# One TensorE slot per attention unit: transposes, values and scores in the same step

### What does this kernel compute?

```python
scores = scale * np.matmul(q_c, k_c.transpose(0, 1, 2, 4, 3))
scores = scores - np.max(scores, axis=-1, keepdims=True)
attn = np.exp(scores)
attn = attn / (np.sum(attn, axis=-1, keepdims=True) + 1e-09)
out = np.matmul(attn, v_c)
...
h = x @ w_in
r = np.maximum(h, 0.0)
g = s * (r * r) + b
return (g @ w_out).astype(np.float32)
...
h = x @ w_in
sp = np.where(h > 20.0, h, np.log1p(np.exp(np.minimum(h, 20.0))))
g = h * np.tanh(sp)
return (g @ w_out).astype(np.float32)
```

### Which lines change?

Transposes of unit k, values of unit k-1 and scores of unit k+1 now stand in one slot after `up`. The transposes write the whole bank of `pre` that the next `up` will use (so they wait for its `relu`, and that `up` waits for ScalarE's copy out of it). A second buffer holds the probabilities of odd units. ScalarE's copy of the transposes moves ahead of `gate_hi`. The scores of the first two later units move from steps 2 and 5 to steps 1 and 3, and their transposes from steps 4 and 7 to 3 and 5.

```diff
-SCORES_STEP = {k: VALUES_STEP.get(k - 1, 2) for k in VALUES_STEP}
-TRANSPOSE_STEP = {k: SCORES_STEP[k] + 2 for k in VALUES_STEP}
+TRANSPOSE_STEP = {k: VALUES_STEP.get(k - 1, 3) for k in VALUES_STEP}
+SCORES_STEP = {k: TRANSPOSE_STEP.get(k - 1, 1) for k in VALUES_STEP}
...
+        probs_odd = sb("probs_odd", [P, 2, KD * CHUNK])
...
+        def probs_of(k, which):
+            return probs_odd[:, :, :] if k >= EARLY and k % 2 == 1 else sets[which]["probs"]
...
+        def transposed_at(k, which, a, b):
+            if k < EARLY:
+                return att_banks[which][:, a, 256 + b * P:256 + (b + 1) * P]
+            return pre[:, (TRANSPOSE_STEP[k] + 1) % 2, (2 * a + b) * P:(2 * a + b + 1) * P]
...
# att_scores
-                    pe.wait_ge(probs_t_done, k)
+                    pe.wait_ge(centred, k)
...
# att_transpose
-                banks = att_banks[which if k < EARLY else BANKS_LATER]
+                if k >= EARLY:
+                    pe.wait_ge(relu_done, TRANSPOSE_STEP[k])
                 for t in range(KD):
                     a, b = t // 2, t % 2
-                    last = nc.tensor.transpose(banks[:, a, 256 + b * P:256 + (b + 1) * P],
-                                               sets[which]["probs"][:, a, b * P:(b + 1) * P], ident[:, :])
+                    last = nc.tensor.transpose(transposed_at(k, which, a, b), probs_of(k, which)[:, a, b * P:(b + 1) * P], ident[:, :])
...
# up
+                if n - 1 in TRANSPOSE_AT:
+                    pe.wait_ge(probs_t_done, TRANSPOSE_AT[n - 1] + 1)
...
# TensorE's steps
+                    if step in TRANSPOSE_AT:
+                        att_transpose(TRANSPOSE_AT[step])
                     if step in VALUES_AT:
                         att_values(VALUES_AT[step])
-                    if step > 0 and step in SCORES_AT:
+                    if step in SCORES_AT:
                         att_scores(SCORES_AT[step])
                     if T == NT and f < LAG2:
                         if f < LAG1:
                             down(T - 1, KF + f - LAG1)
                     elif step >= lag:
                         down((step - lag) // KF, (step - lag) % KF)
-                    if step in TRANSPOSE_AT:
-                        att_transpose(TRANSPOSE_AT[step])
...
# ScalarE's steps
                     if f < KF - 1:
                         relu(T, f)
+                    if step in TRANSPOSE_AT:
+                        att_copy(TRANSPOSE_AT[step])
                     if step > 1:
                         gate_hi(step - 1)
...
                     if step in SOFTMAX_AT:
                         att_exp(SOFTMAX_AT[step])
-                    if step in TRANSPOSE_AT:
-                        att_copy(TRANSPOSE_AT[step])
...
# att_store
-                if k + 1 < NATT:
-                    dve.wait_ge(scores_ready, k + 2)
+                if k + 2 < NATT:
+                    dve.wait_ge(scores_ready, k + 3)
```

More of the change, by code:

```diff
@@ L51 @@
 for _k, _s in VALUES_STEP.items():
-    assert TRANSPOSE_STEP[_k] < _s
+    assert SCORES_STEP[_k] + 1 < TRANSPOSE_STEP[_k] < _s
 PIECE_ORDER = [("in", 0), ("in", 1)]
@@ L170, in scores_of, with transposed_all @@
             return att_banks[banks][:, :, 256:512].rearrange("p a (i n) -> p a i n", i=KD)
+        def transposed_at(k, which, a, b):
+            if k < EARLY:
+                return att_banks[which][:, a, 256 + b * P:256 + (b + 1) * P]
+            return pre[:, (TRANSPOSE_STEP[k] + 1) % 2, (2 * a + b) * P:(2 * a + b + 1) * P]
+        def transposed_all(k, which):
+            if k < EARLY:
+                return att_banks[which][:, :, 256:512]
+            return pre[:, (TRANSPOSE_STEP[k] + 1) % 2, :].rearrange("p (a n) -> p a n", a=2)
         ident_zero = sem("ident_zero")
@@ L312, in scale_early @@
             def scale_early(k, which):
-                probs = sets[which]["probs"].rearrange("p a (i n) -> p a i n", i=KD)
+                probs = probs_of(k, which).rearrange("p a (i n) -> p a i n", i=KD)
                 inv = row_inv_early[:, k, :].rearrange("p (a i) -> p a i", a=2)
@@ L362, in att_values @@
                 v = sets[which]["v"]
-                probs_t = sets[which]["probs"].rearrange("p a (b c n) -> p a b c n", b=2, c=2)
+                probs_t = probs_of(k, which).rearrange("p a (b c n) -> p a b c n", b=2, c=2)
                 o = values_of(which if k < EARLY else BANKS_LATER)
@@ L555, in att_exp @@
                 act.wait_ge(centred, k + 1)
-                probs = sets[which]["probs"]
+                probs = probs_of(k, which)
                 nc.scalar.activation(probs, probs, ACT.Exp, scale=SCALE).then_inc(exp_done, 1)
@@ L560, in att_copy @@
                 act.wait_ge(transposed, k + 1)
-                nc.scalar.activation(sets[which]["probs"], att_banks[which if k < EARLY else BANKS_LATER][:, :, 256:512],
+                nc.scalar.activation(probs_of(k, which), transposed_all(k, which),
                                      ACT.Copy).then_inc(probs_t_done, 1)
```

### What did one profiled run look like?

One profiled execution on the slowest core, in us unless ns is written; L12 is line 12 of the kernel. 1 busy time (PEld: TensorE's weight loads), 2 busy tenths in 40 slices (PEclk: granted clock), 3 DMA queues, 4 the chain that ended last, 5 costly groups with the idle time before them and its releaser, 6 DMA issues.

```text
span 837.5 us, 12387 instructions
## 1 busy us (share of the span) xinstructions
PE 831.4 (99%) x5097; PEld 701.4 (84%) x5097; DVE 541.1 (65%) x922; ACT 355.1 (42%) x619; POOL 6.2 (1%) x10
## 2 busy tenths in 40 slices
PE   8999999999999999999999999999999999999998
PEld 7788888888998888888888888888888888888897
DVE  6756654335546343345558888877887778777886
ACT  4534342223323222333454545544464446444554
POOL 2000000000000000000000000000000000000000
PEclk9999999999999999999999999999999999999999
DMA  9432211001111100012220000100010001000100
GB/s 340 177 117 87 101 38 38 8 32 38 40 39 38 38 14 1 1 47 86 94 76 1 26 25 1 51 1 0 1 51 0 1 1 39 12 2 1 50 2 27
DMA packets 16985, 36.45 MB, mean 44 GB/s; under 512 B 1696, under 2 KB 7584, under 8 KB 16928
## 3 DMA queue, kind: packets, MB, share of 16 engines
q1 hardware_dynamic: 16928, 35.66, 12.4%
HBM read 30.93 MB, written 4.72 MB: 43 GB/s over the span
## 4 chain that ended last, share of the span: by engine, by line
PE 98%; DVE 1%; ACT 0%; issue 0%; DVEq 0%; ACTq 0%
PE sums L437 16%; PE sums L439 16%; PE sums L438 16%; PE pre L417 16%; PE pre L419 15%; PE pre L418 15%; PE pre L370 1%; PE pre L340 1%; PE pre L352 1%; PE pre L469 1%; DVE acts L724 0%; DVE row_max L721 0%; PE pre L390 0%; PE pre L384 0%; PE pre L385 0%; PE sums L370 0%
## 5 line engine op out<-in xcount | busy, mean ns | idle before, releaser
L437 PE MATMUL sums<-g_hi,down_hi 128*128 128x512 f32 (+1 forms) x636 | 236.1, 371 | 0.7 <-DVE g_lo L788 0.7
L439 PE MATMUL sums<-g_hi,down_lo 128*128 128x512 f32 (+1 forms) x636 | 234.4, 369 | 0.0
L438 PE MATMUL sums<-g_lo,down_hi 128*128 128x512 f32 (+1 forms) x636 | 234.4, 369 | 0.0
L417 PE MATMUL pre<-x_hi,up_hi 128*128 128x512 f32 (+1 forms) x632 | 233.7, 370 | 0.1
L419 PE MATMUL pre<-x_hi,up_lo 128*128 128x512 f32 (+1 forms) x632 | 232.4, 368 | 0.0
L418 PE MATMUL pre<-x_lo,up_hi 128*128 128x512 f32 (+1 forms) x632 | 232.3, 368 | 0.0
L775 DVE SCALAR_TENSOR_TENSOR area<-area,s_col 128x512 f32<-128x512 f32 (+1 forms) x80 | 56.0, 700 | 196.3 <-ACT area L581 196.0
L581 ACT ACTIVATE area<-pre 128x512 f32<-128x512 f32 (+1 forms) x80 | 44.3, 554 | 231.3 <-PE pre L419 229.5
L437 PEld LDWEIGHTS sums<-g_hi,down_hi 128*128 128x128 f32 x636 | 119.9, 188 | 21.4 <-DVE g_lo L788 0.9
L439 PEld LDWEIGHTS sums<-g_hi,down_lo 128*128 128x128 f32 x636 | 119.9, 188 | 20.1
L438 PEld LDWEIGHTS sums<-g_lo,down_hi 128*128 128x128 f32 x636 | 119.9, 189 | 19.5
(11 more groups left out here) (85 smaller groups left out, 560.0 us busy)
## 6 DMA issues: line engine op xcount, KB each, us to landing
area<-qk_dram SPq DMA_DIRECT2D x16, 512.0 KB, 3.8
area<-w_in_dram SPq DMA_DIRECT2D x12, 512.0 KB, 3.5
area<-w_out_dram SPq DMA_DIRECT2D x10, 512.0 KB, 3.4
out_dram<-acts SPq DMA_DIRECT2D x16, 256.0 KB, 2.4
area<-v_dram SPq DMA_DIRECT2D x15, 256.0 KB, 4.0
acts<-w_out_dram SPq DMA_DIRECT2D x6, 512.0 KB, 4.6
acts<-w_in_dram SPq DMA_DIRECT2D x4, 512.0 KB, 5.2
acts<-qk_dram SPq DMA_DIRECT2D x2, 512.0 KB, 5.2
```

Of the source, the lines that this page charges most:

```text
L417: nc.tensor.matmul(y, w_hi, xh, start=d == 0, stop=False)
L437: nc.tensor.matmul(y, w_hi, gh, start=f == 0, stop=False)
L438: nc.tensor.matmul(y, w_hi, gl, start=False, stop=False)
L439: last = nc.tensor.matmul(y, w_lo, gh, start=False, stop=f == KF - 1)
```

### How fast was the old version?

| | |
|---|---|
| time, median of 3 | 839.24 us (839.21 to 839.29) |
| profiled execution, its span | 839.34 us, 837.5 us |
| TensorE busy | 831.4 us (99%) |
| VectorE, ScalarE busy | 541.1 us (65%), 355.1 us (42%) |
| chain that ended last | TensorE 98%, VectorE 1% |
| start to start of two 512-column matmuls in a row (59.66 and 59.89 us) | 0.23 us |
| slot with values and scores: last `up` start at 63.07, second `down` start at 64.82 us | 1.75 us |
| slot with scores alone (27.33, 28.61 us) | 1.28 us |
| VectorE from 24.77 us on: last idle time before the next 33.10 us | none |
| TensorE's longest wait for another engine, first at its start, second in the last steps | 1.5 us, 0.7 us |

### What was expected?

The prediction took TensorE to bound the kernel. From 839.24 us it added 0.2 for the slots and 1.6 for waits at the first steps, giving about 841.0 us, range 838.4 to 842.3.

### Did it help?

| | before | after |
|---|---|---|
| time, median of 18 runs each | 839.42 us | 840.88 us |
| lowest and highest run | 839.18 and 839.67 us | 840.64 and 841.74 us |
| profiled execution, its span | 839.34 us, 837.5 us | 841.74 us, 840.0 us |
| TensorE busy | 831.4 us | 830.9 us |

The account below looks back on a forecast made before the run.

Parts of the forecast that it names:

- three cases: Whole kernel time against before: faster by over 0.2% chance 0.15, within 0.2% 0.40, slower by over 0.2% 0.45.
- The change is worth what it costs TensorE: Whole kernel: TensorE, busy 99% of the span, bounds it, so only what is saved or added there counts.
- The transposes of step 3 come too early, by about 1.5 us: Step 3: VectorE's normalising ends near 34.95 us, after TensorE finishes `up`, so the transposes wait some 1.5 us.
- The transposes of step 5 wait another 0.1 us: Step 5: the transposes wait about 0.1 us.
- One slot in place of two saves next to nothing: Attention slots on TensorE: separate slots cost 1.72 us a unit, the shared slot 1.70 to 1.80, or about 1.6.
- The sum, 839.24 and 0.2 for the slots and 1.6 for the waits: Whole kernel: starting time 839.24 us, plus 0.2 for slots and 1.6 for waits, about 841.0 us.
- The 0.2: Slots of 14 units with the extra work at step 3: 0.5 us less to 0.9 more, about 0.2 more.
- the one slot more, at step 3: Step 3: one slot of 64x64 work more, about 0.2 us.
- The way to the other side, 837.2 us,: Shared slot drops both switches, 0.15 us for each of 14 units, and normalising fits in; faster by over 0.2% had 0.15.

### Why was the prediction right?

The prediction was 841.0 us, against 840.88 measured, and slower, which it was, by 1.46 us (interval of the ratio 1.0012 to 1.0025). The main cause of that is a new wait of TensorE of 1.43 us in step 3, for the normalising of the first later attention unit on VectorE. Of its three cases the prediction gave most, 0.45, to slower by over 0.2%, and 0.40 to within 0.2%; 0.18% was measured, and the interval reaches to both sides of the line.

In what follows, dense matmuls are those of the feed-forward layers, a slot is the group of small matmuls between two groups of dense ones, and values and scores are the 64x64 matmuls in it. Normalising is VectorE's work (row sums, reciprocals, a product) on the probabilities that the transposes read.

- *The change is worth what it costs TensorE.* Right. TensorE is busy 99% of the span before and after at full granted clock, and the differences in the stretches that TensorE ran add up to that of the medians.
- *The transposes of step 3 come too early, by about 1.5 us.* Right, and nearly to size. Before, the transposes of this unit ran at 42.01 us, almost 3 us after VectorE had finished normalising at 39.22. The change moved the scores one step earlier and the transposes from the end of step 4 to the middle of step 3. VectorE was already working without a pause there, so doing the centring earlier bought nothing: it normalised until 35.89, behind a split of weights that held it from 32.92 to 34.05, while TensorE was free at 34.52 and started the transposes at 35.95. With the normalising put ahead of that one split, and nothing else changed, the kernel took 839.73 us beside a kernel before of 839.30, so about 1.0 of the 1.46 us went away; the wait was then 0.29 us. With, besides, the transposes put behind the scores, no wait was left and the kernel took 838.44 us, faster than before.
- *The transposes of step 5 wait another 0.1 us.* About half of that came, and in the weight load: VectorE normalised until 48.12 us, the load started at 48.18 and not one matmul ahead, and the slot took 2.24 us where the later ones took 2.19. The transposes themselves started on time, at 48.19.
- *One slot in place of two saves next to nothing, since transposes hand over to 64x64 matmuls more dearly than to dense ones.* Right. A full slot adds 1.73 us to the dense stream, where the two slots apart added 1.72. Transposes handed over to 64x64 matmuls after 0.53 us in all twelve slots that follow step 5, where the prediction had a single place with 0.54; to dense matmuls they had taken 0.35. With the transposes put last in the slot, behind the scores, a full slot took 0.05 us less and the kernel 839.14 us beside a kernel before of 839.30. Of the 1.62 us that this gained on the changed kernel, 0.82 lie in step 3, where the scores fill part of the wait, and about 0.7 in the later slots.
- *The sum, 839.24 and 0.2 for the slots and 1.6 for the waits.* The time rose by 1.46, not 1.8. The waits measured 1.43 and about 0.05. The 0.2 does not follow from its own terms: 1.70 to 1.80 us a unit against 1.72, 14 times, with 0.2 on top, give 0.1 less to 1.3 more, and not 0.5 less to 0.9 more. Two terms were mis-sized. The prediction saw that `up` of step 3 would end about 0.3 us sooner, as the scores of the first unit moved to step 1 and partly filled a wait there, and it counted that only as making the wait longer; it is also a gain (0.37 us measured), which the sum left out. And the one slot more, at step 3, cost about 0.4 us, not 0.2: without the wait it took 3.21 - 1.43 = 1.78 us, 1.32 more than two usual gaps, and taking its transposes and scores out of the later slots gave back 0.43 and about 0.47. The two nearly cancel, so beside the wait the change comes out even. That the forecast came within 0.12 us is in part luck: the sum was 0.34 us too large, and its start, 839.24 from three runs, was 0.18 below the median of 18 runs.
- *The way to the other side, 837.2 us,* needed both a slot that drops its switches, 0.15 us for each of 14 units, and a normalising that fits in. Neither is what this change does. With the normalising put ahead of the split and the transposes put behind the scores, the kernel did come out faster than before, by 0.86 us and not by 2.0: the shared slot still has a change into 64x64 work and one out of it, and the better order gives only 0.05 us a slot.

What stays open: with one or both of these orders changed, what the stretches of the trace give and what the times give differ by about 0.1 us; no run here tells what that is.

### What carries over to other kernels?

When work on the engine that bounds the kernel is moved earlier, look at what the other engine has in its program ahead of the result that is needed: one split of 1.14 us, placed before the normalising, decided this change. Joining two slots saves only the changes of matmul shape that really go away; count them from start to start in the trace, and put next to each other what hands over cheaply. An average hides both: VectorE was 65% busy over the span and had no gap in the few microseconds that mattered.

### What did the runs show of the hardware?

The cost of a change between 128x128 and 64x64 matmuls depends on what stands on either side: into 64x64 work it was 0.09 us over the usual gap from a dense matmul, and four transposes took 0.53 us to reach 64x64 work against 0.35 to reach dense work. Out of 64x64 work the second dense start came 0.11 us late (67.94 to 68.28, against 0.23), and transposes placed there took 0.41 us instead of 0.35. In each of these slots the first weight load of the new shape started with its matmul and not one ahead of it. A load of the same shape that came late for want of data had a like effect: at step 5 the transposes' load started with its matmul, at 48.18 us, and they reached the 64x64 work after 0.58 us.
